# Low rows of q and k on GpSimd, low parts of four weights on VectorE, bit DMAs in SyncE's queue, and another order for the first two heads

## The edit

- The low rows of q and k of all heads (`low_qk`) are made by GpSimd: those of heads 0 to 2 at the start, and those of head h+2 before the first sum of head h. Before, VectorE made those of heads 2 to 15.
- The low parts of the four early weight tiles are made by VectorE, in heads 6, 8, 10 and 12, instead of by GpSimd in heads 5, 7, 9 and 11.
- The two DMAs of each head's bits are issued from SyncE's queue, behind the copies of k's rows, instead of from ScalarE's. The bits' stage has two buffers instead of one.
- Head 2's rows, bits and copies are prepared ahead of head 0's first scores. Head 0 has its first four SCORES in a row, ahead of the MAX units of head 1; its third PV goes to head 1.
- The numbers of idle matmuls change: at the start, and at the start of the experts (13 instead of 8, and 4 more behind the first transposed rows).
- The waits of SyncE and VectorE for the last scatters stand behind the reading of the count that says whether more chunks are to be done, instead of ahead of it.

```diff
-FIRST_HEAD = [("SCORES", 0, 0), ("SCORES", 0, 1), ("MAX", 1, 0), ("BITS", 2, 0), ("SCORES", 0, 2), ("MAX", 1, 1),
-              ("MAX", 1, 2)] + HEAD[9:]
+FIRST_HEAD = [("SCORES", 0, 0), ("SCORES", 0, 1), ("SCORES", 0, 2), ("SCORES", 0, 3),
+              ("MAX", 1, 0), ("MAX", 1, 1), ("MAX", 1, 2), ("SCORES", 0, 4), ("MAX", 1, 3), ("MAX", 1, 4), ("MAX", 1, 5),
+              ("BITS", 3, 0), ("PV", 0, 0), ("PV", 0, 1),
+              ("MAX_T", 1, 0), ("SCORES", 0, 5)]
+SECOND_HEAD = HEAD[:6] + [("PV", -1, 2)] + HEAD[6:]
...
-FIRST_UNITS = [("BITS", 0, 0), ("MAX", 0, 0), ("MAX", 0, 1), ("BITS", 1, 0)] + [("MAX", 0, t) for t in range(2, QT)] + \
-              [("MAX_T", 0, 0)]
-
-IDLE_WORK = {("BITS", 0, 0): 10, ("MAX", 0, 0): 5}
+FIRST_UNITS = [("BITS", 0, 0), ("MAX", 0, 0), ("MAX", 0, 1), ("MAX", 0, 2), ("BITS", 1, 0), ("MAX", 0, 3),
+               ("MAX", 0, 4), ("MAX", 0, 5), ("MAX_T", 0, 0), ("BITS", 2, 0)]
+
+IDLE_WORK = {("BITS", 0, 0): 10, ("MAX", 0, 0): 8}
 IDLE_WORK.update({("MAX", 0, t): 2 for t in range(1, QT)})
-IDLE_WORK["MAX_T", 0, 0] = 9
-IDLE_WORK["SCORES", 0, 0] = 6
+IDLE_WORK["MAX_T", 0, 0] = 5
...
-        stage = sb("bits", [P, S], F32)[0]
+        stage = [sb(f"bits{u}", [P, S], F32)[0] for u in range(2)]
...
@@ SyncE
+            def copy_bits(h):
+
+                i = h % 3
+                sp.wait_ge(s_["bits_done"], h)
+                sp.wait_ge(*low_made(h))
+                sp.wait_ge(*copied(k_hi_copied, h))
+                for dst, row in ((qb[i], 0), (kb[i], K_BITS)):
+                    sp.dma_start(dst[BIT_ROW:BIT_ROW + 2 * BITS, :].bitcast(F32), stage[h % 2][row:row + 2 * BITS, :])\
+                        .then_inc(bits_copied[i], 16)
...
             copy_k_lo(1)
+            copy_k_hi(2)
+            copy_k_lo(2)
+            load_qk(3)
...
+            copy_bits(1)
+            copy_bits(2)
+            load_v(2)
 
             for h in range(HEADS):
-                if h + 3 < HEADS:
+                if h and h + 3 < HEADS:
                     load_qk(h + 3)
                 if h % 2 and h >= 3:
                     load_den(h // 2 - 1)
-                if h + 2 < HEADS:
+                if h and h + 2 < HEADS:
                     copy_k_hi(h + 2)
                     copy_k_lo(h + 2)
+                    copy_bits(h + 2)
...
@@ GpSimd
-            for h in range(2):
+
+            def low_qk(h):
+
                 pool.wait_ge(s_["hi_done"], h + 1)
-                pool.tensor_tensor(qa[h][:, :], qk_T[h][:, :], high_of(h)[:, :].bitcast(F32), ALU.subtract)\
-                    .then_inc(s_["first_low"], 1)
-                pool.wait_ge(s_["first_low"], h + 1)
+                pool.tensor_tensor(qa[h % 3][:, :], qk_T[h % 3][:, :], high_of(h)[:, :].bitcast(F32), ALU.subtract)\
+                    .then_inc(s_["lo_done"], 1)
+
+            for h in range(3):
+                low_qk(h)
+                pool.wait_ge(*low_made(h))
...
             for h in range(HEADS):
+                if h and h + 2 < HEADS:
+                    low_qk(h + 2)
                 add_probs(h, 1)
                 add_probs(h, 2)
                 if h % 2 == 0 and h >= 4:
                     normalise(h // 2 - 2)
-                if h % 2 and 5 <= h < 5 + 2 * EARLY:
-                    low_of_early_w(h // 2 - 2)
...
@@ ScalarE
             round_qk(1)
             k_rows(1)
+            round_qk(2)
             q_rows(0)
+            k_rows(2)
             q_rows(1)
-            copy_bits(1)
+            q_rows(2)
 
             for h in range(HEADS):
                 n, b = QT * h, h + 2
+                ahead = h and b < HEADS
                 exponential(n)
-                if b < HEADS:
+                if ahead:
                     round_qk(b)
...
-                if b < HEADS:
-                    copy_bits(b)
                 exponential(n + 3)
...
@@ VectorE
-                if h >= 2:
-                    dve.wait_ge(*bits_there(h - 1))
+                if h >= 3:
+                    dve.wait_ge(*bits_there(h - 2))
...
             minus_maxima(0)
+            bits(2)
...
-                if b < HEADS:
+                if h and b < HEADS:
                     bits(b)
-                    low_qk(b)
                 if a < HEADS:
                     maximum(a, 2)
                     maximum(a, 3)
                     maximum(a, 4)
                 if h % 2 and h >= 3:
                     inverse_den(h // 2 - 1)
+                if h % 2 == 0 and 6 <= h < 6 + 2 * EARLY:
+                    low_of_w(h // 2 - 3)
                 if a < HEADS:
                     maximum(a, 5)
                     minus_maxima(a)
...
@@ TensorE
-                    if unit == ("SCORES", 0, 0):
-                        for _ in range(IDLE_WORK[unit]):
-                            pe.matmul(banks[:, 6, 0:P], ident[:, :], ident[:, :], start=True, stop=True)
...
-            idle_work(8)
+            idle_work(13)
...
             rows_T(0)
+            idle_work(4)
```

More of the change, by code:

```diff
@@ L67 @@
         ("MAX_T", 1, 0), ("SCORES", 0, 5)]
-FIRST_HEAD = [("SCORES", 0, 0), ("SCORES", 0, 1), ("MAX", 1, 0), ("BITS", 2, 0), ("SCORES", 0, 2), ("MAX", 1, 1),
-              ("MAX", 1, 2)] + HEAD[9:]
-def units_of(h):
-    return [(kind, h + ahead, i) for kind, ahead, i in (HEAD if h else FIRST_HEAD) if 0 <= h + ahead < HEADS]
-FIRST_UNITS = [("BITS", 0, 0), ("MAX", 0, 0), ("MAX", 0, 1), ("BITS", 1, 0)] + [("MAX", 0, t) for t in range(2, QT)] + \
-              [("MAX_T", 0, 0)]
-IDLE_WORK = {("BITS", 0, 0): 10, ("MAX", 0, 0): 5}
+FIRST_HEAD = [("SCORES", 0, 0), ("SCORES", 0, 1), ("SCORES", 0, 2), ("SCORES", 0, 3),
[3 more added lines that the diff above has]
+SECOND_HEAD = HEAD[:6] + [("PV", -1, 2)] + HEAD[6:]
+def units_of(h):
+    order = FIRST_HEAD if h == 0 else SECOND_HEAD if h == 1 else HEAD
+    return [(kind, h + ahead, i) for kind, ahead, i in order if 0 <= h + ahead < HEADS]
+FIRST_UNITS = [("BITS", 0, 0), ("MAX", 0, 0), ("MAX", 0, 1), ("MAX", 0, 2), ("BITS", 1, 0), ("MAX", 0, 3),
+               ("MAX", 0, 4), ("MAX", 0, 5), ("MAX_T", 0, 0), ("BITS", 2, 0)]
+IDLE_WORK = {("BITS", 0, 0): 10, ("MAX", 0, 0): 8}
 IDLE_WORK.update({("MAX", 0, t): 2 for t in range(1, QT)})
-IDLE_WORK["MAX_T", 0, 0] = 9
-IDLE_WORK["SCORES", 0, 0] = 6
+IDLE_WORK["MAX_T", 0, 0] = 5
 PSUM_ORDER = [x for x in FIRST_UNITS + sum([units_of(_h) for _h in range(HEADS)], [])
@@ L235, in build @@
         names += "const_loaded gates_loaded rows_loaded row8_loaded gated const_step const_ready rows_ready thr_step proj_step proj_ready table_in consts2 row_step".split()
-        names += "first_bits first_rows others_ready hi_done first_low lo_done k_rows_done q_rows_done pj_done bits_done m_done max_done mt_done neg_done".split()
+        names += "first_bits first_rows others_ready hi_done lo_done k_rows_done q_rows_done pj_done bits_done m_done max_done mt_done neg_done".split()
         names += "st_done exp_done sum_step pv_done eps_ready od_ready den_done den_ready".split()
@@ L279, in low_made @@
         def low_made(h):
-            return (s_["first_low"], h + 1) if h < 2 else (s_["lo_done"], h - 1)
+            return s_["lo_done"], h + 1
         def high_of(h):
@@ L329, in reached @@
                 eng.wait_ge(s_[name], value)
+        all_scattered = [(signal, 16 * EXPERTS // 2) for signal in scattered]
         FURTHER = ["onehot", "next", "slots", "info", "token", "rows", "scatter1", "scatter2", "scatter_rows",
@@ L337, in after, with over_further @@
             pool_settled(eng)
-        def over_further(eng, body):
+        def over_further(eng, body, finished=()):
             eng.wait_ge(s_["ctrl_ready"], 1)
@@ L343, in over_further @@
             with eng.If(n > 0):
+                for signal, count in finished:
+                    eng.wait_ge(signal, count)
                 with eng.Fori(0, CHUNKS) as c:
@@ L505, in _ @@
                 load_expert(e, 3)
-            for i in range(2):
-                sp.wait_ge(scattered[i], 16 * EXPERTS // 2)
             w1_v = w1.rearrange("e (c p) f -> e p c f", p=P)
@@ L516, in further @@
                 sp.dma_start(w2_sb[:, 0, :, :], w2_v[bass.ds(e, 1)].squeeze(0)).then_inc(s_["o_weights"], 16)
-            over_further(sp, further)
+            over_further(sp, further, all_scattered)
         @block.gpsimd
@@ L580, in add_probs @@
                 pool.tensor_tensor(total, before_it, part, ALU.add).then_inc(s_["sum_step"], 1)
[L582 to L586, removed]
             def normalise(pair):
@@ L711, in round_qk @@
                     act.wait_ge(s_["first_rows"], 1)
-                    act.wait_ge(s_["first_low"], 1)
+                    act.wait_ge(*low_made(0))
                     act.wait_ge(*copied(k_hi_copied, 0))
@@ L726, in q_rows @@
                 act.activation(qa[h % 3][D:P, :], qk_T[h % 3][0:D, :], ACT.Copy).then_inc(s_["q_rows_done"], 1)
[L728 to L736, removed]
             def exponential(n):
@@ L913, in _ @@
             dve.wait_ge(s_["table_in"], 1)
```

(14 more changed lines are left out.)

## The program it belongs to

```python
# attention: 16 heads (2 x 8), 768 positions, head size 64
bits   = (einsum(q or k, proj) > 0)                  # 6 bits each
mask   = bucket(q_bits)[:, :, :, None] == bucket(k_bits)[:, :, None, :]
scores = where(mask, q @ k.T / sqrt(64), -1e9)
attn   = exp(scores - max(scores));  attn /= attn.sum(-1) + 1e-09
x      = attn @ v                                    # to 1536 x 512
# feed-forward
h = x @ w_in                                         # 512 x 2048
x = where(h > 0, h, exp(min(h, 0)) - 1) @ w_out      # 2048 x 512
# experts: tokens with x @ w_skip > 0 go to e = argmax(x @ w_gate)
out = x;  out[token] += gate * (relu(x @ w1[e]) @ w2[e])
```

## Where the time went without the edit

| what | value |
|---|---|
| time, median of 3 runs | 634.61 us (634.24 to 636.96) |
| profiled execution: time, span | 633.74 us, 631.6 us |
| busy over the span: TensorE, VectorE, ScalarE, GpSimd | 96%, 57%, 46%, 39% |
| chain of waits: TensorE, VectorE, DMA issues of ScalarE | 87%, 4%, 2% |
| GpSimd, one sum of probabilities (L580, x64) | 1760 ns |
| ScalarE's queue, one bit DMA issued (L735) | 0.74 us |
| VectorE, one row maximum (L944, x96) | 951 ns |
| granted clock of TensorE, 30 to 40, 515 to 520, 520 to 525 us | 0.87, 0.72, 0.59 |

### Its profile

One profiled execution on the slowest core, in us unless ns is written; L12 is line 12 of the kernel. 1 busy time (PEld: TensorE's weight loads), 2 busy tenths in 40 slices (PEclk: granted clock), 3 DMA queues, 4 the chain that ended last, 5 costly groups with the idle time before them and its releaser, 6 DMA issues.

```text
span 631.6 us, 8469 instructions
## 1 busy us (share of the span) xinstructions
PE 604.7 (96%) x3202; PEld 466.0 (74%) x3202; DVE 360.9 (57%) x563; ACT 289.4 (46%) x415; POOL 243.4 (39%) x180
## 2 busy tenths in 40 slices
PE   7799999999998999999999999999999979999996
PEld 6555655655665556888888888888888869999995
DVE  7666777776676622464422656538854355666561
ACT  3455667676677655444434333343322413333430
POOL 6366678887978893080020200000000545211121
PEclk9999999999999999999999999999999989999999
DMA  6222344452532303620043000026555259998000
GB/s 170 77 68 69 66 130 105 113 150 52 163 86 50 69 26 134 192 100 2 0 150 133 1 1 1 17 111 221 200 184 164 86 193 384 390 338 309 16 12 26
DMA packets 36904, 75.16 MB, mean 119 GB/s; under 512 B 9244, under 2 KB 11292, under 8 KB 36864
## 3 DMA queue, kind: packets, MB, share of 16 engines
q1 hardware_dynamic: 34704, 69.47, 34.7%
q0 software_dynamic: 1280, 3.65, 1.6%
q10 hardware_dynamic: 880, 1.50, 0.8%
HBM read 59.27 MB, written 8.44 MB: 107 GB/s over the span
## 4 chain that ended last, share of the span: by engine, by line
PE 87%; DVE 4%; issue 2%; ACT 2%; ACTq 2%; DMA 2%; POOL 0%; SPq 0%; POOLq 0%; DVEq 0%
PE banks L1369 21%; PE banks L1377 21%; PE banks L1514 9%; PE banks L1323 8%; PE banks L1535 7%; PE banks L1310 5%; PE banks L1286 5%; PE banks L1311 4%; PE banks L1334 2%; PE banks L1271 2%; ACTq L735 2%; DVE q_lo_hi_T L918 2%; ACT probs L744 1%; DVE bits L935 1%; PE banks L1341 1%
## 5 line engine op out<-in xcount | busy, mean ns | idle before, releaser
L1369 PE MATMUL banks<-x_hi,w_split 128*128 128x512 f32 x384 | 126.4, 390 | 0.9 <-ACT probs L744 0.9
L580 POOL TENSOR_TENSOR probs_sum<-probs_sum,probs 128x768 f32<-128x768 f32 x64 | 112.6, 1760 | 27.1 <-ACT probs L744 21.4
L1377 PE MATMUL banks<-w_split,g_hi 128*128 128x512 f32 x384 | 118.7, 390 | 0.0
L1107 DVE SCALAR_TENSOR_TENSOR g<-g,banks 128x512 f32<-128x512 f32 x48 | 33.0, 687 | 133.5 <-ACT g L848 133.5
L744 ACT ACTIVATE probs<-banks 128x768 f32<-128x768 f32 x96 | 77.3, 808 | 67.4 <-PE banks L1311 46.8
L944 DVE TENSOR_REDUCE row_max_pad<-banks 128x1 f32<-128x768 f32 x96 | 89.7, 951 | 27.7 <-PE banks L1286 25.8
L845 ACT ACTIVATE g<-banks 128x512 f32<-128x512 f32 x48 | 28.7, 598 | 157.0 <-PE banks L1369 156.9
L1369 PEld LDWEIGHTS banks<-x_hi,w_split 128*128 128x128 f32 x384 | 72.1, 188 | 17.5 <-ACT probs L744 1.2
L1377 PEld LDWEIGHTS banks<-w_split,g_hi 128*128 128x128 f32 x384 | 71.7, 188 | 14.7
L1310 PE MATMUL banks<-q_lo_hi_T,k_hi_lo_T 128*128 128x384 f32 x192 | 70.3, 366 | 7.6 <-DVE row_max_pad L944 6.6
L1377 PE MATMUL banks<-w_split,g_lo 128*128 128x512 f32 x192 | 74.7, 389 | 0.0
(11 more groups left out here) (162 smaller groups left out, 883.2 us busy)
## 6 DMA issues: line engine op xcount, KB each, us to landing
expert_w<-in_moe_w SPq DMA_DIRECT2D x32, 1024.0 KB, 6.9
w_raw<-in_w_tiles SPq DMA_DIRECT2D x16, 512.0 KB, 5.3
qk_T<-in_qk_t SPq DMA_DIRECT2D x14, 384.0 KB, 4.7
v_nat<-in_v SPq DMA_DIRECT2D x16, 192.0 KB, 3.4
k_hi_lo_T<-q_hi_rows_T SPq DMA_DIRECT2D x16, 192.0 KB, 2.5
k_hi_lo_T<-q_lo_hi_T SPq DMA_DIRECT2D x16, 192.0 KB, 2.9
rden_rows<-den_rows SPq DMA_DIRECT2D x16, 192.0 KB, 3.6
out<-y SPq DMA_DIRECT2D x6, 512.0 KB, 3.0
```

The lines of the kernel that those rows point to most:

```text
L580: pool.tensor_tensor(total, before_it, part, ALU.add).then_inc(s_["sum_step"], 1)
L1107: dve.scalar_tensor_tensor(gb[:, g % 2, :], gb[:, g % 2, :], -1.0, banks[:, g % 2, 0:BN], ALU.add, ALU.max).then_inc(s_["g_ready"], 1)
L1369: mm = pe.matmul(banks[:, g % 2, 0:BN], w, x, start=(c == 0 and i == 0), stop=(c == KC - 1 and i == 2))
L1377: mm = pe.matmul(banks[:, 2 + t, :], g, W[:, j, part, :], start=(j == 0 and i == 0), stop=(j == FT - 1 and i == 2))
```

## On the chip

The edit saved 3.1% of the run time.

The kernel after takes 615.41 us (median of 4 runs, 614.50 to 616.48) against 634.42 us for the kernel before in the same session: ratio 0.9693, 95% interval 0.9663 to 0.9724, so 19 us or 3.1% faster. The forecast was 617 us, 610 to 626.

The account below looks back on a forecast made before the run. TensorE was taken to bound the attention part, held longer per head than its matmuls need. 13 + 4.5 + 1 - 2 = 16.5 us off 634.6 gave about 618, put at 617 us as low-clock slices may shrink; range 610 to 626.

Parts of the forecast that it names:

- the length of head 14: Attention heads: head 14, without low rows or bit work, lasts 12.10 us against 13.85, so about 1.1 us winnable per usual head.
- 1.0 us a head, 13 us: Usual attention heads: removing both waits was counted as 1.0 us for each of 13 heads, 13 us.
- 0.8 us a head to the low rows: Middle of a head: TensorE's weight loads stand still 0.80 us for a maximum queued behind VectorE's low rows.
- 0.3 us to the DMAs: Middle of a head: ScalarE's two bit DMAs, 1.5 us of issue, hold back the exponential, worth another 0.3 us.
- The first head: Head 0: four scores together and earlier rows cut 17.10 us to about 12; 4.5 us won after 0.7 us for one product.
- The weights' low parts: Four early weight tiles, made on VectorE in the heads: may cost 0.5 us each, 2 us together.
- The end: End of the kernel and start of the experts: earlier end waits and TensorE kept busy may give 1 us.
- The strongest way to no gain: Heads: GpSimd's operations at 2.2 us beside VectorE fill 13.9 us; time stays near 635 us; chance within 0.5%: 0.05.

## Afterwards

### Why the prediction was right, and where its terms were not

**Main cause.** The kernel is 19 us faster (634.4 to 615.4 us), and most of that lies in heads 1 to 13: 179.2 us before, 168.3 us after, 10.9 of the 18.3 us between the two profiled executions. Two waits in the middle of each of these heads are gone: TensorE no longer waits for a row maximum queued behind VectorE's low rows, nor for an exponential queued behind ScalarE's two DMA issues. With both moves undone, and all else of the change kept, heads 1 to 13 take 182.8 us instead of 168.3 us and the kernel 629.0 us. That is 14.5 us, or 1.1 us a head, as forecast from the length of head 14, which has neither wait; 1.0 us a head, 13 us, was booked. A usual head shows the same: 13.85 us before and 13.87 with both undone, 12.75 after. Two other changes take 3.6 of the 14.5 us back inside these heads. One is the product moved from head 0 to head 1: with both moves undone head 1 takes 14.74 us, before 13.85. The other is the weights' low parts on VectorE: heads 6, 8 and 10 take about 14.41 us with both moves undone, about 13.44 before.

**How that splits was wrong.** The forecast gave 0.8 us a head to the low rows and 0.3 us to the DMAs, as read from the idle times of one head. With the low rows alone back on VectorE heads 1 to 13 take 9.8 us more (624.9 us in all), with the DMAs alone back on ScalarE 8.3 us more (623.5 us): 0.75 and 0.64 us a head, which with 1.1 us for both means that the waits lie partly side by side. In the trace before, the DMAs' share was hidden: TensorE was already late from the first wait, so its loads stood only 0.36 us for the second, against 1.20 us with the DMAs alone back:

```profile
97.22 0.74 ACTq L735 DMA_DIRECT2D q_hi_rows_T<-bits  x1
...
97.98 0.74 ACTq L735 DMA_DIRECT2D k_hi_rows_T<-bits  x1
...
98.84 0.81 ACT L744 ACTIVATE probs<-banks 128x768 f32<-128x768 f32 x1 [1.56 <-POOL probs_sum L580]
...
99.70 0.30 PEld L1286 LDWEIGHTS banks<-k_hi_rows_T,q_hi_rows_T 96*128 96x128 f32 x2 [0.36 <-ACT probs L744]
```

The profile puts the exponential's wait down to a sum of GpSimd, which happens to end (98.69) just before the DMA issues do (98.72). It isn't the sum: with the DMAs on SyncE and the low rows on VectorE the same exponential starts at 90.81 us while the same sum runs until 91.77. Starting from both undone, the low rows' move alone wins 6.2 us (182.8 to 176.5) and the DMAs' move alone 4.7 us (182.8 to 178.1) of the 14.5 us.

**The first head.** About 12 us was forecast for it, and 4.5 us won by its new order and earlier rows, with 0.7 us taken off for the product moved to head 1. Measured: 10.55 us instead of 17.10, starting 1.25 us later, so head 1 begins 5.3 us earlier; less the product's 0.65 us that is 4.6 us. The size was right; the order given as one of its reasons has next to no part in it. With the old order of the first two heads the kernel takes 616.0 us, at the same ratio, and head 2 begins within 0.12 us. In the trace before, TensorE waits 2.29 us in head 0 for a maximum behind head 2's bits and low rows:

```profile
24.88 1.36 DVE L935 TENSOR_SCALAR bits<-banks,bit_thresholds 44x384 f32<-44x384 f32 x2
...
26.27 0.96 DVE L918 TENSOR_TENSOR q_lo_hi_T<-qk_T,q_hi_rows_T 128x768 fp32r<-128x768 f32 x1
...
28.27 0.45 PE L1310 MATMUL banks<-q_lo_hi_T,k_hi_lo_T 128*128 128x384 f32 x1 [2.29 <-DVE row_max_pad L944]
```

In the kernel after, both are done before head 0's scores. The forecast also left out the clock. In the kernel before it falls to half in head 0, behind that wait, though TensorE is at work again from 28.27 us; in the kernel after and in all six other runs with head 2's rows prepared early it stays full. First two stretches of the kernel before, then the same two of the kernel after (the columns are the stretch, its length, busy us of TensorE, its weight loads, VectorE, ScalarE, GpSimd, then the granted clock, DMA share, GB/s):

```profile
20.00:30.00 10.00, 6.48 (x29) 4.24 (x28) 5.96 (x7) 4.81 (x7) 3.77 (x3) 0.96 0.26 60
30.00:40.00 10.00, 9.97 (x50) 5.94 (x51) 6.61 (x8) 5.28 (x8) 5.74 (x4) 0.87 0.22 63
...
20.00:30.00 10.00, 9.67 (x50) 6.89 (x51) 7.10 (x9) 3.73 (x5) 6.88 (x4) 1.00 0.27 75
30.00:40.00 10.00, 9.98 (x55) 6.69 (x55) 6.75 (x9) 7.57 (x12) 8.35 (x5) 1.00 0.36 85
```

By 0.96 and 0.87 of 10 us each the clock was at half for about 3.4 us, in which TensorE was busy throughout (from 28.27 us on its matmuls stand back to back), so an estimate of its cost is 1.7 us. TensorE's idle time in head 0 fell by 3.2 us (3.55 to 0.35), and head 2's bit matmuls and one product, 0.65 us each, moved out of it; with the clock that makes 6.2 of the 6.55 us. Which change removed the idle time and kept the clock up, the earlier rows, the bits' copies or the other number of idle matmuls at the start, no run separates.

**The weights' low parts.** A loss of 2 us was forecast. With them back on GpSimd the kernel takes 612.6 us, so they cost about 3 us by the ratios and 2.0 us by the two profiled executions. The mechanism was right: 2.32 us on VectorE delays the last maximum of heads 6, 8 and 10, which last 13.30 us instead of 12.75, 1.7 us in all. In head 12 it costs nothing, which is 13.56 us long in both. The rest of the 3 us may be the clock, whose mean was 0.989 to 0.994 in the four runs of the kernel after and 0.992 to 0.995 in the four with the weights back; that isn't shown.

**The end.** 1 us was forecast for the earlier waits and the idle matmuls; 2.1 us were won in the experts. With the idle matmuls as before the kernel takes 617.3 us, about 1.7 us more. The intervals overlap, but the granted clock shows the half-speed stretch reaching into the first expert's matmuls without them, as in the kernel before. So most of what was won here is likely theirs. The moved end waits give nothing: from the start of VectorE's last operation to the end it is 5.6 us before (625.96 to 631.6) and 5.7 us after (607.63 to 613.3).

**The strongest way to no gain didn't come.** It had GpSimd's sums at 2.2 us, and GpSimd full. Such a sum did take 2.22 us in the kernel before beside VectorE's low rows, but these left VectorE with the change: the sums take 1.75 us on average in the kernel after, 1.81 before, and only the few beside VectorE's weight parts still take up to 2.67 us. GpSimd is busy for 147.6 of the 168.3 us of heads 1 to 13; even with the weights put back on it, at 152.5 of 166.6 us, the heads got no longer (1.7 us shorter, in fact).

### What to carry to other kernels

Take what a change can win from a stretch of the same kernel that lacks the work in question, here a late head, rather than from the sum of its waits: the total came out right to 0.1 us a head while the split by waits was wrong. Two waits that follow each other in one rotation of buffers hide one another in a trace, so a move tried alone can look poorer than it is: the DMAs' move wins 4.7 us alone and 8.3 us on top of the other. And before a part is moved to make room on an engine, see whether that engine is full: GpSimd had room for the weights, and moving them away cost 2 to 3 us.

### What the runs showed of the hardware

The same subtraction of 128x768 took VectorE 0.96 us alone (at 26.27 us of the kernel before) and 2.34 us when GpSimd was in the middle of an addition. In the run with the low rows on VectorE, GpSimd's addition starts at 87.58 and ends at 89.40 us; VectorE's subtraction, started at 87.88 us, ends at 90.22, that is 0.82 us after it: it did nearly all its work once GpSimd was done, rather than at a lower rate. The subtraction for the weights ends 1.08 us after GpSimd's 1.81 us in the same way (103.48 to 105.80 beside 102.91 to 104.72), where it takes 1.23 us alone. The delay goes both ways: GpSimd's next addition, started at 89.55 us while that subtraction ran, took 2.22 us instead of 1.69. The Trainium skill says this in "SBUF — State Buffer", section "SBUF: two separate sides", where the port pair that the two engines share is an exclusive lock for a whole instruction and the loser is blocked; the rows above agree, but for the 0.14 to 0.15 us that VectorE had already done. The row maxima read PSUM and took 0.89 to 0.96 us throughout, beside GpSimd or not. So for such a subtraction, with two SBUF inputs, the price on VectorE is its own time and the rest of GpSimd's running instruction in front of it.

The granted clock of TensorE was 0.78 in a stretch in which it was busy all the time (490 to 495 us of the kernel after): it was 1.00 from 490 to 492 us and 0.70 from 492 to 494, so it fell from 2.4 to 1.2 GHz near 492.8 us, after 4.3 us of short matmuls of 9 columns and transposes. A full busy row doesn't promise a full clock.
